# Multipliers of the row statistics read from PSUM, and two row buffers in turn with the scatters spread over three heads

**Trace summary.** How to read it: one execution, slowest core, us unless ns; L and a number is a source line. 1 busy time by engine, 2 the same in 40 slices (tenths; PEclk the granted TensorE clock), 3 DMA queues, 4 the chain that set the end, 5 groups by cost and what they waited for, 6 DMA issues and landing times.

```text
span 1502.3 us, 26023 instructions
## 1 busy us (share of the span) xinstructions
PE 1377.9 (92%) x8296; PEld 1170.0 (78%) x8297; DVE 643.2 (43%) x1466; ACT 539.4 (36%) x1026; POOL 418.2 (28%) x368
## 2 busy tenths in 40 slices
PE   5999888979987299999999999999589999999999
PEld 5877766867876278888888888888479999989998
DVE  6886776787783411111111111111273444344432
ACT  4665654655664022222222222222123232222222
POOL 5443444336422200523415134150261010101000
PEclk9999988999998599999999999999799999999999
DMA  6544445336431413553645536451531010101000
GB/s 183 153 125 152 129 154 160 95 118 225 124 106 55 135 70 120 187 176 131 230 149 193 172 135 237 151 185 42 168 127 47 17 63 0 63 0 63 0 21 22
DMA packets 67968, 175.87 MB, mean 117 GB/s; under 512 B 9280, under 2 KB 13504, under 8 KB 67520
## 3 DMA queue, kind: packets, MB, share of 16 engines
q0 software_dynamic: 25792, 79.70, 16.3%
q1 hardware_dynamic: 28288, 70.16, 14.0%
q10 hardware_dynamic: 13824, 25.17, 5.0%
HBM read 143.51 MB, written 27.53 MB: 114 GB/s over the span
## 4 chain that ended last, share of the span: by engine, by line
PE 80%; DVE 5%; issue 5%; DMA 4%; POOL 3%; ACT 1%; ACTq 1%; POOLq 0%; DVEq 0%; SPq 0%
PE ps L1096 5%; PE ps L1098 5%; PE ps L1097 5%; PE ps L1107 5%; PE ps L1109 5%; PE ps L1108 5%; PE ps L1020 5%; PE ps L1173 4%; PE ps L1174 4%; PE ps L1172 4%; PE ps L1158 4%; PE ps L1156 4%; PE ps L1157 4%; PE ps L1035 4%; PE ps L1011 3%
## 5 line engine op out<-in xcount | busy, mean ns | idle before, releaser
L433 POOL TENSOR_TENSOR w_lo<-w_raw,w_hi 128x1024 fp32r<-128x1024 f32 x64 | 153.6, 2406 | 145.2 <-DMA w_hi<-chunks 111.4
L877 DVE TENSOR_TENSOR ht_lo<-ps,ht_hi 128x512 fp32r<-128x512 f32 x86 | 55.4, 687 | 260.0 <-ACT ht_hi L473 260.0
L734 DVE TENSOR_REDUCE row_max<-ps 128x1 f32<-128x576 f32 x160 | 120.6, 754 | 91.8 <-PE ps L1012 88.5
L498 ACT ACTIVATE e_sb<-ps,stat,exp_scale 128x576 f32<-128x576 f32 x160 | 133.8, 836 | 45.8 <-DVE stat L745 45.5
L1096 PE MATMUL ps<-w_hi,xb_hi 128*128 x344 | 140.8, 409 | 2.4 <-DVE xb_lo L871 2.4
L1107 PE MATMUL ps<-w_hi,ht_hi 128*128 x344 | 139.8, 407 | 2.5 <-DVE ht_lo L877 2.5
L1098 PE MATMUL ps<-w_hi,xb_lo 128*128 x344 | 137.3, 399 | 0.0
L1097 PE MATMUL ps<-w_lo,xb_hi 128*128 x344 | 137.1, 399 | 0.0
L1109 PE MATMUL ps<-w_hi,ht_lo 128*128 x344 | 136.3, 396 | 0.0
L1108 PE MATMUL ps<-w_lo,ht_hi 128*128 x344 | 136.2, 396 | 0.0
L1156 PE MATMUL ps<-xt_hi,w_hi 128*128 (+1 forms) x384 | 131.9, 344 | 2.6 <-DVE xt_lo L910 1.7
(11 more groups left out here) (178 smaller groups left out, 2640.5 us busy)
## 6 DMA issues: line engine op xcount, KB each, us to landing
w_raw<-chunks SPq DMA_DIRECT2D x80, 512.0 KB, 3.3
w_hi<-chunks POOLq DMA_DIRECT2D x16, 2048.0 KB, 12.1
xb<-x_routed ACTq DMA_DIRECT2D x45, 256.0 KB, 2.7
y_routed<-y_sb ACTq DMA_DIRECT2D x43, 256.0 KB, 2.4
k_raw<-k SPq DMA_DIRECT2D x32, 288.0 KB, 3.1
q_pair<-q POOLq DMA_DIRECT2D x32, 288.0 KB, 3.7
k_hi<-k POOLq DMA_DIRECT2D x32, 288.0 KB, 4.4
w_hi<-chunks POOLq DMA_DIRECT2D x16, 512.0 KB, 6.7
```

**Timings so far.**

- median of three runs: 1502.68 us
- lowest and highest: 1500.51, 1509.66 us
- the profiled execution: 1503.87 us, span 1502.3 us
- TensorE busy: 1377.9 us (92%)
- VectorE busy: 643.2 us (43%)
- ScalarE busy: 539.4 us (36%)
- GpSimd busy: 418.2 us (28%)
- mean granted clock of TensorE: 0.958 of full speed
- shares of the chain that ended last: TensorE 80%, VectorE 5%, issue 5%, DMA 4%, GpSimd 3%

**Reference program.**

```python
scores = scale * np.matmul(q, k.transpose(0, 1, 3, 2))
thresh = np.max(scores, axis=-1, keepdims=True) - tau
scores = np.where(scores >= thresh, scores, -1000000000.0)
scores = scores - np.max(scores, axis=-1, keepdims=True)
attn = np.exp(scores)
attn = attn / (np.sum(attn, axis=-1, keepdims=True) + 1e-09)
return np.matmul(attn, v).astype(np.float32)
```

```python
logits = x @ w_gate
noise_scale = np.log1p(np.exp(x @ w_noise))
noisy_logits = logits + noise_scale * noise
top2 = np.argpartition(-noisy_logits, 2, axis=1)[:, :2]
...
h = np.maximum(x[mask] @ w1[e], 0.0)
out[mask] += top2_w[mask, k, None] * (h @ w2[e])
```

**Patch.** The two multipliers of the row statistics (`st_mul`) lie no longer in SBUF but in PSUM, in the last two columns of banks 0, 2 and 4, one copy for each place of a score tile; all else that L745 reads stays where it was. `x_stage` and its copy are gone. There are two buffers `x_rows`, and the batches use them in turn: TensorE and the scatters read those of batch b-1 while VectorE writes those of batch b. The router's transposes begin two tiles earlier (`X_AT` 7 for 9), and the rest of the router with them. The 10 scatters of a batch stand in three heads: three after the split of the head at which the indices are waited for (before, ahead of that split), two in the next head, and five in head 1 of the batch after. In the last batch with routing they stand together. VectorE waits for the scatters of two batches ago before it writes head 0. The loops over the middle batches are written out on TensorE, VectorE and GpSimd.

```diff
@@ -99,7 +99,6 @@
         exp_scale = sb("exp_scale", [P, 1], F32)
-        st_mul = sb("st_mul", [P, 2], F32)
         st_add = sb("st_add", [P, 2], F32)
@@ -125,8 +124,7 @@
         fold = sb("fold", [P, DH], F32, a)
-        x_rows = sb("x_rows", [P, NT, D], F32, a)
-        x_stage = sb("x_stage", [P, NT, D], F32, a)
+        x_rows = [sb(f"x_rows{i}", [P, NT, D], F32, a) for i in range(2)]
         xr_t = sb("xr_t", [P, 2, KC, P], F32, a)
@@ -210,6 +208,9 @@
+        def st_mul(i):
+            return ps[:, 2 * i, 510:512]
+
         T_BANK, O_BANK = 6, 7
@@ -224,7 +225,7 @@
-        X_AT = 9
+        X_AT = 7
         GATE_AT = X_AT + 4
...
@@ -281,11 +282,6 @@
                           .then_inc(w_raw_ld[(h // 2) % 2], 16)
-                    if h == 2 and stage:
-
-                        sp.wait_ge(sm["o_done"], CREDIT + 3 * H * b)
-                        sp.wait_ge(sm["rows_free"], CREDIT + b - 1)
-                        sp.dma_start(x_stage[:, :, :], x_rows[:, :, :]).then_inc(sm["staged"], 16)
                     if h > 0 or stage:
@@ -381,13 +377,10 @@
                     pool.dma_start(w_hi[:, col], chunks[bass.ds(c, 1), :, :]).then_inc(w_hi_ld[0], 16)
-                if route and h == H - 1:
-
-                    pool.wait_ge(sm["idx_ready"], CREDIT + b)
-                    carry_wait(pool, b - 1)
-                    scatter(x_stage, 0, 3)
                 if route and h == H:
-                    scatter(x_stage, 6, 2 * NT)
+                    scatter(x_rows[(b - 1) % 2], 3, 5)
+                if b > 1 and h == 1:
+                    scatter(x_rows[b % 2], 5, 7)
                 pool.wait_ge(hi_loaded[s], 32 * (b * (H // 2) + h // 2 + 1))
@@ -395,8 +388,13 @@
                                         ALU.subtract).then_inc(sm["split_done"], 1)
+                if b > 1 and h == 1:
+                    scatter(x_rows[b % 2], 7, 2 * NT)
                 if route and h == H - 1:
-                    scatter(x_stage, 3, 6)
+
+                    pool.wait_ge(sm["idx_ready"], CREDIT + b)
+                    carry_wait(pool, b - 1)
+                    scatter(x_rows[(b - 1) % 2], 0, 3)
                 if h % 2 == 0:
@@ -407,18 +405,15 @@
                 if route and not more:
-                    scatter(x_stage, 6, 2 * NT)
-                if route and more:
-                    pool.wait_ge(sm["scattered"], 16 * 2 * NT * b)
-                    pool.sem_inc(sm["rows_free"], 1)
+                    scatter(x_rows[(b - 1) % 2], 3, 2 * NT)
             split_heads(0, False, True)
-            with pool.Fori(1, NB - 1) as b:
+            for b in range(1, NB - 1):
                 split_heads(b, True, True)
             pool.wait_ge(sm["idx_ready"], CREDIT + NB)
-            scatter(x_rows, 0, 2 * NT, idx_last)
+            scatter(x_rows[(NB - 1) % 2], 0, 2 * NT, idx_last)
             def weight_set(e, par):
@@ -645,15 +640,17 @@
             nc.vector.memset(q_pair[:, :, S:NT * P].bitcast(F32), 0.0).then_inc(sm["zero_x"], 1)
-            nc.vector.memset(x_rows[LAST:P, NT - 1, :], 0.0).then_inc(sm["zero_x"], 1)
+            for i in range(2):
+                nc.vector.memset(x_rows[i][LAST:P, NT - 1, :], 0.0).then_inc(sm["zero_x"], 1)
             nc.vector.memset(p_sb[:, :, S:NT * P], 0.0).then_inc(sm["zero_x"], 1)
             nc.vector.tensor_scalar(exp_scale[:, :], flag[:, :], SCALE, None, ALU.mult)
-            nc.vector.tensor_scalar(st_mul[:, 0:1], flag[:, :], -SCALE, None, ALU.mult)
-            nc.vector.tensor_copy(st_mul[:, 1:2], flag[:, :])
+            for i in range(3):
+                nc.vector.tensor_scalar(st_mul(i)[:, 0:1], flag[:, :], -SCALE, None, ALU.mult).then_inc(sm["zero_x"], 1)
+                nc.vector.tensor_copy(st_mul(i)[:, 1:2], flag[:, :]).then_inc(sm["zero_x"], 1)
             nc.vector.memset(st_add[:, 0:1], 0.0)
@@ -742,7 +739,7 @@
                     dve.wait_ge(sm["max_done"], CREDIT + b * TILES + t + 1)
-                    nc.vector.scalar_tensor_tensor(out=stat[:, slot(t), :], in0=st_mul[:, :],
+                    nc.vector.scalar_tensor_tensor(out=stat[:, slot(t), :], in0=st_mul(slot(t)),
                                                    scalar=row_max[:, slot(t):slot(t) + 1], in1=st_add[:, :],
@@ -767,12 +764,12 @@
                     dve.wait_ge(sm["inverted"], CREDIT + b * H + h + 1)
-                    if h == 0 and route:
-
-                        dve.wait_ge(sm["staged"], CREDIT + 16 * b)
+                    if h == 0 and b > 1:
+
+                        dve.wait_ge(sm["scattered"], 16 * 2 * NT * (b - 1))
                     lo, hi, r = tiles[0], tiles[-1] + 1, rows_of(tiles[-1])
                     nc.vector.tensor_tensor(
-                        x_rows[0:r, lo:hi, (h % H) * DH:(h % H + 1) * DH], sums[0:r, 0:hi - lo, :],
+                        x_rows[(b if h >= 0 else b - 1) % 2][0:r, lo:hi, (h % H) * DH:(h % H + 1) * DH], sums[0:r, 0:hi - lo, :],
                         row_rcp[0:r, h % 2, lo:hi].unsqueeze(2).to_broadcast([r, hi - lo, DH]),
@@ -793,14 +790,8 @@
-            batch(0, False, True)
-            start = base[0] + n_chain[0]
-            with dve.Fori(1, NB - 1) as b:
-                base[0], n_chain[0] = start + (b - 1) * LINKS_PER_BATCH, 0
-                batch(b, True, True)
-                assert n_chain[0] == LINKS_PER_BATCH, n_chain[0]
-            base[0], n_chain[0] = start + (NB - 2) * LINKS_PER_BATCH, 0
-            batch(NB - 1, True, False)
+            for b in range(NB):
+                batch(b, b > 0, b < NB - 1)
@@ -952,7 +943,7 @@
             pe.wait_ge(sm["consts"], CREDIT + 11 + NE)
-            pe.wait_ge(sm["zero_x"], CREDIT + 4)
+            pe.wait_ge(sm["zero_x"], CREDIT + 11)
             pe.wait_ge(sm["ld_const"], CREDIT + 32)
@@ -975,10 +966,10 @@
                         if i == 0:
-                            pe.wait_ge(sm["staged"], CREDIT + 16 * b)
+                            pe.wait_ge(sm["o_done"], CREDIT + 3 * H * b)
                         for n in range(2):
                             k = 2 * (i % 2) + n
-                            pe.transpose(beside(t)[:, n, 0:P], x_stage[:, i // 2, k * P:(k + 1) * P], ident[:, :])
+                            pe.transpose(beside(t)[:, n, 0:P], x_rows[(b - 1) % 2][:, i // 2, k * P:(k + 1) * P], ident[:, :])
                     if GATE_AT <= t <= G_DONE and (t - GATE_AT) % 2 == 0:
@@ -1060,9 +1051,8 @@
             batch(0, False, True)
-            with pe.Fori(1, NB - 1) as b:
-                batch(b, True, True)
-            batch(NB - 1, True, False)
+            for b in range(1, NB):
+                batch(b, True, b < NB - 1)
...
```

More of the change, by code:

```diff
@@ L235, in build_program @@
             xt_tp xt_ev gate_done g_copied z_neg z_exp z_ln gap_ready gap_exp taken_done rank_done rank_read
-            idx_ready staged scattered rows_free pad_ready padded tab_done
+            idx_ready scattered pad_ready padded tab_done
             chunk_lo x_loaded xt_done xhi_done xlo_done s1_done relu_done ht_done hhi_done hlo_done
@@ L1073, in _ @@
                     for k in range(KC):
-                        tr = pe.transpose(ps[:, j % 2, k * P:(k + 1) * P], x_rows[:, j, k * P:(k + 1) * P], ident[:, :])
+                        tr = pe.transpose(ps[:, j % 2, k * P:(k + 1) * P], x_rows[(NB - 1) % 2][:, j, k * P:(k + 1) * P], ident[:, :])
                     tr.then_inc(sm["xt_tp"], 1)
@@ L1194, in _ @@
             dense(NG - 1, False)
-LINKS_PER_BATCH = 30
 def kernel(q, k, v, tau, moe_w_gate, moe_w_noise, moe_noise, moe_w1, moe_w2, moe2_w_in, moe2_w_out):
```

**Effect.** The changed kernel took 1462.51 us (median of four runs, 1460.14 to 1467.72) against 1502.68 us before (four runs, 1500.51 to 1509.66). By the medians it is 40 us, or 2.7%, faster. The forecast was 1458 us in a range of 1438 to 1486. The profiled execution of the changed kernel took 1467.72 us, its span is 1466.1 us. It is the slowest of the four, so the two traces lie 36 us apart where the medians lie 40.

The account below looks back on a forecast made before the run. Attention was taken to be bound by TensorE, busy at a lowered clock and held by two waits per routed batch. Waits 19 us, clock 15 and statistics' step 11 sum to 45 us less: 1458 us, range 1438 to 1486.

Parts of the forecast that it names:

- VectorE held by GpSimd: Statistics' step in attention: one operand in PSUM ends the stretching, freeing 33 us of VectorE's time, 11 us reaching the end.
- The staging copy: Routed batches: TensorE's waits for the copy into the staging buffer fall away, 7.2 us.
- The forecast's sum: Whole kernel: 19 us of waits, 15 us of clock and 11 us of the statistics' step, together 45 us.
- The index wait: Routed batches: moving it behind the split saves TensorE 8.1 us, and some 4 us more for the last routed batch.
- The clock: TensorE in three routed batches: without long stops it recovers part of the 10% lacking, 5 us each, 15 us.
- The way to the other side: Attention: scatter landings or late-fetched loops stop the pipeline as before, PSUM brings nothing: about 1518 us; slower by over 1%: 0.04.
- the room it argued from: Attention: batch 0 takes 96 us against 118 for each routed batch, so there is room for the 45 us.

**Why the prediction was right.**

The kernel became 40 us faster because three stops of the attention pipeline went: VectorE's holds by GpSimd (14 to 18 us), the staging copy (about 15 us, 20 with the written-out loops that the two buffers need) and TensorE's wait for the next head's low parts (13 us). Each of these has an interval of 4 to 13 us on either side, so only their order of size is shown.

**VectorE held by GpSimd.** The forecast was that the statistics' step (128 x 2 elements, mean 429 ns) is stretched while GpSimd computes, that one operand in PSUM frees it, that VectorE saves 33 us, and that a third, 11 us, reaches the end. VectorE saved 34.5 us (68.6 to 34.1 us over 160 steps). With the multipliers alone in PSUM the kernel took 1493.5 us against 1507.6 us, 14 us less (11 to 19); with only them put back into SBUF in the changed kernel the ratio rose by 1.2%, some 18 us (6 to 30). The longest of these steps fell from 3484 to 222 ns. The mechanism was right; the size was perhaps 3 to 7 us too small, which the intervals do not show. Batch 0, which has neither routing nor a copy, shows the cause cleanly: 3.8 us less out of 11.2 us of VectorE's time, and in all traces 93.0 to 96.8 us with the multipliers in SBUF against 87.5 to 89.3 with them in PSUM.

**The staging copy.** It was forecast at 7.2 us of TensorE's waits and some of the low clock behind them. With the two buffers and written-out loops alone the kernel took 1492.0 us against 1511.5 us, 20 us less; with the loops alone 1503.2 us against 1507.6 us, 4 us, with an interval that begins at nothing. So the buffers bring about 15 us (5 to 24 by the intervals), of which TensorE's waits are half. The rest was not taken apart: VectorE too had waited for this copy, 8.2 us in three batches. The forecast's sum had no term for the loops, and the runs neither confirm nor refute that.

**The index wait: about right in size, wrong in its cause.** The forecast was that the wait for the indices moves behind the split of its head, and that this takes away 12 us of TensorE's waits for the next head's low parts. The step that failed is the first half. With the wait put back ahead of the split, the kernel lost nothing (1454.7 us, ratio 0.9615), and TensorE had no such wait. The prediction had not priced the router's start two tiles earlier, which brings the indices forward: in the trace they come 86.3 to 87.5 us after the first tile of the batch, and 91.4 to 92.4 us with that alone put back, which took 1463.2 us against 1459.8. With both put back: 1472.7 us, and 11.5 us of waits for the low parts. So the stop was worth 13 us, but two edits each suffice to remove it, as long as the scatters are spread: with ten of them in front of the next low parts, wait behind the split and late start, TensorE still waited 5.7 us. In the traces its removal took 15 us off the routed batches, 10 of TensorE's idle time and 5 of its busy time at a higher clock, and 4 us came back behind attention.

**The clock.** It was forecast to give back 15 us in the routed batches. It gave 19.7 us there: the same matmuls took 296.2 us for 315.9, at 0.97 to 0.98 for 0.89 to 0.94. Then 8.4 us were lost behind attention, where TensorE ran mostly at 0.5 (1.2 GHz) instead of part of the time at full clock. The net is 11 us. That loss was not forecast; with it the clock's term came out 4 us short in this trace. In a second trace of the same kernel the batches gave 19.7 us too, and only 4.9 were lost behind them, so the net was the 15 of the forecast. The Trainium skill, page "TensorE: Matmul & The Clock Gate", Part 1, says that the clock stands at 1.2 or 2.4 GHz according to how busy TensorE has been; the rows agree in that the batches with fewer stops have the higher clock, 0.97 for 0.90.

**The way to the other side** was that VectorE waits for scatters that land late, which was to give 1518 us. Nothing of it came: up to the last tile the changed kernel has no wait of VectorE for a scatter. Its figure does not follow from its own words either: new stops as long as the old ones, with nothing from PSUM, leave about 1503 us. What did come is smaller and was not forecast: the router's early start puts steps that read two SBUF tensors beside GpSimd's work. They are held (one of them 1969 ns on average, for 163 before and 162 with the late start), and TensorE waits 8.8 us for their result. The forecast's comparison of a routed batch with batch 0, 118 against 96 us, was of stretches of round length; from tile to tile it is 113.6 to 125.3 against 93.2, so the room it argued from was there.

The parts add up. The multipliers alone are worth 1.0%, the buffers with the loops 1.3%, the index stop 0.9% (0.9772 to 0.9679); together 3.2%, against 2.9% and 3.2% measured for the whole change on two chips. The last part is the difference of two of these kernels and fits by its making; what was tested is that the first two add up to the 2.3% of the kernel that has both. The forecast's sum was 45 us. That it lies so near the 40 measured does not confirm each term: the multipliers came out larger, the net of the clock in the first trace smaller, and the stop at the low parts goes by an edit that the forecast did not price as well as by the one it credited.

**What to carry to other kernels.**

Look at the longest of a small VectorE instruction, not its median: 128 x 2 elements that take 0.2 us and sometimes 3.5 us are held by something, and where their ends match GpSimd's, one operand in PSUM frees them. Count only a part of the freed time: here 14 of 34 us reached the end. Look also at what an edit in time moves beside GpSimd's work: starting the router earlier brought the indices forward and got its own steps held. When a change holds two remedies for one stop, put each back alone and both together; with one alone put back here, either seemed worth little or nothing, and both together were worth 13 us.

**What the runs showed of the hardware.**

The router's last stretch, between the last score tile and the first expert matmul, took from 47.7 to 56.2 us in the traces of this study, with VectorE's busy time always at 19.9 us. The difference is TensorE's busy time at a lower clock, and it varies for one and the same program: the changed kernel on another chip had

```profile
420.29:472.80 52.51, 19.70 (x132) 17.59 (x132) 19.90 (x80) 9.74 (x18) 9.72 (x10) 0.59 0.27 91
```

against 56.05 us with 23.29 us busy above. Two stretches of the first trace show how it falls, with no long stop ahead:

```profile
424.25:427.00 2.75, 1.52 (x15) 1.04 (x15) 2.58 (x7) 0.91 (x2) 0.00 (x0) 1.00 0.02 6
427.00:432.00 5.00, 4.17 (x28) 3.44 (x30) 0.41 (x4) 1.45 (x4) 0.00 (x0) 0.55 0.00 0
```

TensorE's longest wait there is 1.11 us, and the clock falls to 1.2 GHz (0.55, then 0.50 of full speed in the next 18 us). The kernel before, with the same 1.5 us busy in the 3 us behind its last tile, kept full clock for some 10 us more:

```profile
469.04:472.00 2.96, 1.53 (x15) 1.05 (x15) 2.76 (x8) 1.11 (x2) 0.00 (x0) 1.00 0.00 0
472.00:477.00 5.00, 3.91 (x46) 3.33 (x46) 0.25 (x2) 1.80 (x6) 0.00 (x0) 1.00 0.00 0
477.00:482.00 5.00, 3.86 (x33) 3.49 (x33) 0.74 (x4) 1.68 (x3) 0.00 (x0) 1.00 0.00 0
```

The longest wait there is 1.11 us too. What decides between the two was not tried. It is worth up to 8 us in a kernel whose runs differ by 8.
